# Attention with pooled keys and two MLPs: the layout in which turned probabilities and the row of sums cross memory is changed

## The edit

`turned`, `pt_hi` and `pt_lo` get the group of partitions as their slowest free dimension and the chunk of keys next. A move then reads one run of 768 floats (3 KB) on each of 32 partitions, and writes one such run: 32 pieces of 3 KB, in place of 192 pieces of 512 bytes. The number of moves stays 16, and their bytes too. The transposes write their blocks in an order that fits this. The moving operand of `value` becomes 4 runs of 128 floats, 3 KB apart. The splits of L603 and L814 take 4 runs of 256 floats in place of one run of 1024. The row of sums is laid out with the partition slowest, so that each partition writes its 4 floats as one piece of 16 bytes (128 pieces) in place of 512 pieces of 4 bytes; `inv_b` is then read in `scale_x` with a step of 4 floats.

```diff
-        turned = sb("turned", [128, KB, SUB, 32])
-        pt_hi = sb("pt_hi", [128, KC, TOK], F32R)
-        pt_lo = sb("pt_lo", [128, KC, TOK], F32R)
+        turned = sb("turned", [128, GROUPS, KC, SUB, 32])
+        pt_hi = sb("pt_hi", [128, GROUPS, KC, SUB * 32], F32R)
+        pt_lo = sb("pt_lo", [128, GROUPS, KC, SUB * 32], F32R)
@@ of_subtile, move
-            return part[:, :, :].rearrange("k c (i s u) -> k c i s u", s=SUB, u=32)[:, :, :, j, :]
+            return part[:, :, :, 32 * j:32 * j + 32].rearrange("k i c u -> k c i u")
-            src = turned[32 * i:32 * i + 32, :, :, :].rearrange("p (c g) s u -> p c g (s u)", g=GROUPS)
             for g in range(GROUPS):
-                dst = pt_lo[32 * g:32 * g + 32, :, 128 * i:128 * i + 128].bitcast(F32)
-                eng.dma_start(dst, src[:, :, g, :]).then_inc(turned_in, 16)
+                dst = pt_lo[32 * g:32 * g + 32, i, :, :].bitcast(F32).rearrange("k c t -> k (c t)")
+                src = turned[32 * i:32 * i + 32, g, :, :, :].rearrange("k c s u -> k (c s u)")
+                eng.dma_start(dst, src).then_inc(turned_in, 16)
@@ spread_inv
-                sp.dma_start(inv_row[0, :].rearrange("(s p) -> p s", p=128), inv_sum[:, :],
-                             allow_slow_non_contiguous=True).then_inc(inv_out, 16)
+                sp.dma_start(inv_row[0, :].rearrange("(p s) -> p s", p=128), inv_sum[:, :]).then_inc(inv_out, 16)
@@ value
-                                    (pt_hi[:, c, :], pt_lo[:, c, :]), c == 0, c == KC - 1)
+                                    (pt_hi[:, :, c, :], pt_lo[:, :, c, :]), c == 0, c == KC - 1)
@@ split_pt_hi, and split_pt_lo likewise
-                nc.scalar.activation(pt_hi[:, c:c + 2, :], pt_lo[:, c:c + 2, :].bitcast(F32), ACT.Copy)\
+                nc.scalar.activation(pt_hi[:, :, c:c + 2, :], pt_lo[:, :, c:c + 2, :].bitcast(F32), ACT.Copy)\
@@ turn
-                nc.vector.transpose(turned[:, :, j, :],
-                                    probs[:, j, :].rearrange("p (b u) -> p b u", u=32)).then_inc(turned_done, 1)
+                nc.vector.transpose(turned[:, :, :, j, :],
+                                    probs[:, j, :].rearrange("p (c g u) -> p g c u", c=KC, g=GROUPS)).then_inc(turned_done, 1)
@@ scale_x
-                                        inv_b[:, :].rearrange("c (s i u) -> c i s u", s=SUB, u=32),
+                                        inv_b[:, :].rearrange("c (i u s) -> c i s u", s=SUB, u=32),
```

More of the change, by code:

```diff
@@ L22 @@
 KC = KEYS // 128
-KB = KEYS // 32
 HALF_KEYS = KEYS // 2
@@ L129, in attention_mlp_mlp @@
         all_probs = probs[:, :, :].rearrange("p s k -> p (s k)")
-        all_turned = turned[:, :, :, :].rearrange("p b s u -> p (b s u)")
+        all_turned = turned[:, :, :, :, :].rearrange("p g c s u -> p (g c s u)")
         kv_slot = [relu[:, 0, :], relu[:, 1, :], w_raw[:, :], kv_late[:, :], act_full[:, 0, :], act_full[:, 1, :]]
@@ L808, in turn @@
                     positive(dve, turned_in, MOVES * (a - 1))
-                nc.vector.transpose(turned[:, :, j, :],
-                                    probs[:, j, :].rearrange("p (b u) -> p b u", u=32)).then_inc(turned_done, 1)
+                nc.vector.transpose(turned[:, :, :, j, :],
+                                    probs[:, j, :].rearrange("p (c g u) -> p g c u", c=KC, g=GROUPS)).then_inc(turned_done, 1)
             def split_pt_lo(a, c):
                 dve.wait_ge(pt_hi_done, KC // 2 * (a - 1) + c // 2 + 1)
-                nc.vector.tensor_tensor(pt_lo[:, c:c + 2, :], pt_lo[:, c:c + 2, :].bitcast(F32),
-                                        pt_hi[:, c:c + 2, :].bitcast(F32), ALU.subtract).then_inc(pt_lo_done, 1)
+                nc.vector.tensor_tensor(pt_lo[:, :, c:c + 2, :], pt_lo[:, :, c:c + 2, :].bitcast(F32),
+                                        pt_hi[:, :, c:c + 2, :].bitcast(F32), ALU.subtract).then_inc(pt_lo_done, 1)
             def split_early_lo(j):
```

## The computation

```
s = scale * (q @ k.T);  a = exp(s - s.max(-1));  a /= a.sum(-1) + 1e-09;  x = a @ v
h = x @ w_in;   y1 = (h / (1 + exp(-1.702 h))) @ w_out      # 128 -> 2048 -> 128
h = relu(y1 @ w2_in);   y = (h * h) @ w2_out                # 128 -> 2048 -> 128
```

## The kernel as it stood

| | us |
|---|---|
| timed runs, median of 3 | 2566.37 |
| the profiled execution's own time | 2581.91 |
| its span, first to last instruction | 2580.1 |
| TensorE busy | 2528.9 (98%) |
| VectorE busy | 2136.3 (83%) |
| ScalarE busy | 1721.3 (67%) |
| share of the 16 DMA engines' time, queue of SyncE | 27.2% |

### Its profile

How to read it: one execution, slowest core, us unless ns; L and a number is a source line. 1 busy time by engine, 2 the same in 40 slices (tenths; PEclk the granted TensorE clock), 3 DMA queues, 4 the chain that set the end, 5 groups by cost and what they waited for, 6 DMA issues and landing times.

```text
span 2580.1 us, 34545 instructions
## 1 busy us (share of the span) xinstructions
PE 2528.9 (98%) x11352; PEld 2113.9 (82%) x11352; DVE 2136.3 (83%) x2286; ACT 1721.3 (67%) x1983; POOL 164.9 (6%) x131
## 2 busy tenths in 40 slices
PE   6999999999999999999999999999999999999999
PEld 5778888887888888888888788888888888888887
DVE  6778888887888888878888788888888888878876
ACT  3757667766676667766676666767676667666666
POOL 5000000000000000000000000000000000000000
PEclk8999999999999999999999999999999999999999
DMA  6212422243222211232223422232112212232220
GB/s 201 46 46 53 82 45 45 45 59 75 45 45 46 65 37 37 44 66 37 37 37 45 65 37 37 37 59 51 37 37 52 58 37 37 45 65 37 33 37 9
DMA packets 208582, 129.23 MB, mean 50 GB/s; under 512 B 40352, under 2 KB 184992, under 8 KB 208544
## 3 DMA queue, kind: packets, MB, share of 16 engines
q1 hardware_dynamic: 207248, 125.20, 27.2%
q10 hardware_dynamic: 1296, 3.54, 0.3%
HBM read 42.07 MB, written 12.68 MB: 21 GB/s over the span
## 4 chain that ended last, share of the span: by engine, by line
PE 83%; SPq 6%; DMA 4%; DVE 3%; ACT 2%; issue 2%; ACTq 0%; DVEq 0%
PE sums L308 14%; PE sums L310 14%; PE sums L309 14%; PE h_bank L308 11%; PE h_bank L310 11%; PE h_bank L309 11%; SPq L230 6%; DMA pt_lo<-turned 3%; PE s_bank L308 3%; PE s_bank L310 2%; PE s_bank L309 2%; DVE pt_lo L814 1%; ACT relu L633 1%; ACT act_full L638 1%; ACT pt_hi L603 1%
## 5 line engine op out<-in xcount | busy, mean ns | idle before, releaser
L838 DVE TENSOR_TENSOR act_lo<-act_full,act_hi 128x1024 fp32r<-128x1024 f32 x768 | 1015.2, 1322 | 30.9 <-ACT act_hi L615 4.5
L845 DVE CAST act_hi<-act_full 128x1024 fp32r<-128x1024 f32 x764 | 541.0, 708 | 196.1 <-ACT act_full L638 126.3
L627 ACT ACTIVATE act_full<-h_bank 128x1024 f32<-128x1024 f32 x384 | 394.3, 1027 | 376.0 <-PE h_bank L310 321.9
L308 PE MATMUL h_bank<-in_hi,w_hi 128*128 128x512 f32 x1536 | 600.9, 391 | 10.3 <-DVE in_lo L834 9.3
L308 PE MATMUL sums<-act_hi,w_hi 128*128 128x512 f32 x1536 | 598.2, 389 | 2.4 <-ACT w_raw L649 1.3
L310 PE MATMUL sums<-act_lo,w_hi 128*128 128x512 f32 x1536 | 599.3, 390 | 0.0
L310 PE MATMUL h_bank<-in_lo,w_hi 128*128 128x512 f32 x1536 | 598.6, 390 | 0.0
L309 PE MATMUL h_bank<-in_hi,w_lo 128*128 128x512 f32 x1536 | 598.5, 390 | 0.0
L309 PE MATMUL sums<-act_hi,w_lo 128*128 128x512 f32 x1536 | 597.6, 389 | 0.0
L633 ACT ACTIVATE relu<-h_bank 128x1024 f32<-128x1024 f32 x384 | 392.5, 1022 | 121.4 <-PE h_bank L310 118.9
L638 ACT ACTIVATE act_full<-relu 128x1024 f32<-128x1024 f32 x384 | 407.3, 1061 | 10.6
(11 more groups left out here) (118 smaller groups left out, 1848.7 us busy)
## 6 DMA issues: line engine op xcount, KB each, us to landing
pt_lo<-turned SPq DMA_DIRECT2D x752, 96.0 KB
inv_b<-inv_row SPq DMA_DIRECT2D x48, 256.0 KB, 4.5
y_t<-w_raw SPq DMA_DIRECT2D x48, 256.0 KB, 4.3
q_raw<-q_t SPq DMA_DIRECT2D x46, 256.0 KB, 4.2
kv_late<-kv_t SPq DMA_DIRECT2D x12, 512.0 KB, 4.9
relu<-w_all SPq DMA_DIRECT2D x8, 256.0 KB, 5.3
probs<-kv_t SPq DMA_DIRECT2D x2, 512.0 KB, 10.5
turned<-kv_t ACTq DMA_DIRECT2D x2, 512.0 KB, 14.1
```

Of the source, the lines that this page charges most:

```text
L308: nc.tensor.matmul(out, w_parts[0], m_parts[0], start=start, stop=False)
L627: nc.scalar.activation(act_full[:, p % 2, :], h_bank[p % 2][:, :], ACT.Gelu_apprx_sigmoid)\
L838: nc.vector.tensor_tensor(act_lo[p % 4][:, :], act_full[:, p % 2, :], act_hi[p % 4][:, :].bitcast(F32), ALU.subtract).then_inc(act_split, 1)
L845: nc.vector.tensor_copy(act_hi[p % 4][:, :], act_full[:, p % 2, :]).then_inc(act_hi_done, 1)
```

## Forecast, written ahead of the run

TensorE, 98% busy with a floor of 52.0 us a tile, was taken as the bound. From 2566.4 us, start 5.5 + tile 3 5.8 + steady waits 2 - small costs 0.8 = 12.5 gave 2554, range 2541 to 2565.

## Timing with the edit

The kernel now needs 0.62% less time.

The changed kernel took 2549.9 us (median of 4 runs, 2549.65 to 2551.3), beside 2565.99 us (4 runs, 2564.61 to 2567.3) for the kernel before: a ratio of 0.9938, 95% interval 0.9921 to 0.9956, and 16.1 us less. The forecast was 2554 with 2541 to 2565. The profiled execution took 2551.3 us, with a span of 2549.5; both are 30.6 less than before.

What follows compares the result with a forecast made beforehand.

Steps and rivals of the forecast that it cites:

- The cause of the chokes: DMA rate at 10 to 50 GB/s amid the moves: 512 separate 4-byte writes of the row hold up moves behind them.
- The row's landing: Row of sums in 128 pieces lands in 4.5 us, so the first MLP starts at 47.4 to 47.6, gain 5.5 us.
- The moves' issue: SyncE's 16 moves a tile: 0.4 us each (0.35 to 0.65), so 6.4 us in place of 10.4.
- Tile 3: TensorE's 2.97 us wait, 2.5 lost at half clock and 0.3 for the restart go: 5.8 us.
- Steady tiles: After the 13 other waits of `value` go, TensorE itself bounds each tile at 52.0 us; 18.0 us gained when profiled.
- The profiled sum: Profiled execution: 2581.9 - 5.5 - 5.8 - 18.0, plus 0.3, about 2553 us.
- From there to the timed median: Timed median 2566.4, floor hardly above 2553: at most 13.5 us removable, about 2 of it steady waits.
- Costs: Transposes 0 (up to 0.1 us), `value` 0, `scale_x` (L828) 0.3 us more (0 to 0.7); 0.8 us unpriced small costs.
- The cover: Slack behind `scale_x` on VectorE before TensorE reads the pair: 2.3 us, hiding its longer time after the first tile.
- Rival 1: Steady waits are in the timed runs too, so all 29 us go: 2537 us; chance 8%.
- Rival 2: Row lands no sooner, memory latency counts; start gains 0, tile 3 perhaps 3 to 5: 2562 to 2564 us; 14%.
- rival 3: `value` slows from its 4 runs: 24 ns on each of 860 passes, 21 us, giving 2575 us; chance 6%.

Runs made afterwards that it cites:

- row_tile0: The kernel before with the new row and its reading for tile 0 only, all else as before: 2584.53 us, ratio 0.9951.
- row_only: The kernel before with the new row of 16-byte pieces and its reading in every tile, moves as before: 2549.75 us, ratio 0.9819.

## Review

### Why the prediction was right, and where it wasn't

- *The cause of the chokes* was read rightly: they end as the row lands, and putting the write back, or behind the moves, brings and removes them. That it is a matter of how many pieces there are was wrong: 512 pieces of 4 bytes cost nothing 8 bytes apart.
- *The row's landing*: I took 4.5 us within 3.5 to 10.9; it was 1.4 to 3.1, under the lower bound. The bound was drawn from a fetch of 256 KB, a far row. It changed the start little, because `value` of tile 0 became the limit at 44.15: TensorE started at 47.07, said to be 47.4 to 47.6, gain 6.1 for 5.5. Some tiles on, at 101.25 before and 94.78 after, it is 6.5: the low clock behind the old start (0.53 from 53.0 to 56.5), which the sum had left out, is gone too. What I named as next late (the fetch, at 44.2) wasn't.
- *The moves' issue*: 0.4 us each was taken, 0.59 measured; it hardly moved. The last issue ended 10.1 us after the first, not 6.4. The forecast stood on the other end of that range: even so, ScalarE no longer waits, since the data follow at once.
- *Tile 3*: the wait of 2.97 us for `split_pt_lo` and the stretch at half clock are gone. TensorE now waits 1.15 us for GpSimd's low part of x at 132.72, ahead of that stretch. The row's issue two tiles on comes at 241.53 in place of 252.62, so the start and tile 3 gave 11.1 us together: 4.6 for the 5.8 of tile 3.
- *Steady tiles*: 52.02 us, tile after tile, as said.
- *The profiled sum*: 2553 was worked out for the profiled execution's own time, a gain of 29; it took 2551.3, a gain of 30.6. This step held.
- *From there to the timed median* is the step that failed. "They hold at most 13.5 us of what I remove" took 2553 as the floor; it was 2550, and the timed runs lost 16.1. I gave the steady waits 2 us and said that they "may be largely the profiler's". Less the 11.1 of start and tile 3, 5.0 us are left for them here, 19.5 in the profiled execution, and about 37 in the comparison with 48 us between the two, if start and tile 3 are worth the same there. The profiler adds nothing visible, with steady waits or without: the profiled execution took 2595.46 us in the kernel with the write put back (median 2595.22) and 2572.81 in the one with the moves alone (2572.68 to 2579.19); without such waits it took 2551.3 in the changed kernel and 2549.57 with the row alone. The profiled 2581.91 lies between the medians of the kernel before in the several comparisons. Why it was 15.5 over its own timed runs stays open. The sum also priced each steady restart at 0.3 us and the half clock at tile 3 alone; `row_tile0` shows the half clock behind a wait of 2.21 us in a steady tile, and 14.0 us of longer busy time in all. The forecast held because start and tile 3, which hang on no coincidence, were most of the gain in the comparison that decided, and that was partly luck: against the 2597.5 us of the next one, the same reasoning would have named too small a gain.
- *Costs*: transposes 971 ns for 968, `value` without any cost, L828 +0.40 us within the bound of 0.7, and hidden. The cover was 1.7 us, not 2.3: I read one pair's margin on TensorE and left out ScalarE's buffer between the two engines.
- *Rival 1* was half right: the steady waits are in the timed runs. *Rival 2* fell with the row's 1.4 us, and *rival 3* with `row_only` (its 860 passes should read 864, which moves its 21 us by nothing that matters). The Trainium skill's rule that the DMA engines do a read-modify-write below 512 bytes ("DMA: Bandwidth & Descriptors", Specifications) does not decide here: pieces of 16, 8 and spaced 4 bytes, all below that size, landed in medians of 1.4 to 4.0 us, and only adjacent ones of 4 bytes took 8.6. The Trainium skill's rule on 16-byte lines ("Advanced Engine Details and Errata", SBUF Cachelines) agrees with L828: 1.07 us with a step of 16 bytes, and 0.84 for two instructions with a step of 8, against 0.67 without.

### What to carry to other kernels

A transfer of 2 KB can be the dearest in a kernel: look at the time from issue to landing of the smallest ones, and at the DMA rate of what is issued behind them, not at their bytes. Lay a small write out so that a partition's elements stay together, or issue it behind what is urgent. When a wait comes and goes from tile to tile in one trace, do not price it by the gap between the profiled and the timed runs: here its share of the timed runs went from 5 to about 37 us between comparisons. And count what a wait does to the clock behind it, which no sum of idle times shows.

### What the runs showed of the hardware that I had not expected

- 512 writes of 4 bytes into adjacent places of one 2 KB row in device memory landed in 8.6 us and brought the DMA engines down to 10 to 50 GB/s meanwhile, for unrelated copies inside the core too. 8 bytes apart they landed in 4.0, 16 apart in 3.1, 64 apart in 3.0; 256 adjacent pieces of 8 bytes in 3.1, 128 of 16 bytes in 1.4. (The spaced ones were issued 0.37 us behind the kernel's own row, the others with nothing right before them.)
- The same program took 2566, 2570 and twice 2597 us in different comparisons, the last three on three different chips, and about 2550 in all without that write. What makes the chokes longer in one than in another, the chip or something else, was not found.
- A wait of TensorE for 2.21 us in a steady tile was followed by a granted clock of 0.50 (the 1.2 GHz level) from 582 to 584 us. In that profiled execution the same matmuls kept TensorE busy for 14.0 us more than in the changed kernel, slow stretches and restarts together.
- Issue of a copy from 32 partitions to 32: 0.59 us with 32 pieces of 3 KB or of 1.5 KB, 0.61 with 192 pieces of 512 bytes.
